# Windowed attention with a routed expert layer: the additive mask on VectorE with the row maximum, in place of mask matmuls on TensorE

## The edit

The mask matmuls go, and with them their operands. A float32 tile `barrier` in SBUF holds the mask with its sign turned (built by GpSimd, spread to six query tiles by ScalarE, its ends set by VectorE). The queries are scaled by the negative factor, so the banks hold negated scores. VectorE makes one `tensor_tensor_reduce` per query tile, three per bank: barrier plus bank, written to a new SBUF tile `masked`, with the row minimum as its second output. ScalarE's exponential reads `masked` with scale -1. TensorE's wait ahead of the next step's scores is for `max_done`, where it was for `exps_done`.

```diff
-    SCALE = 1.0 / math.sqrt(D)
+    SCALE = -1.0 / math.sqrt(D)
...
-            mask = sb("mask", [P, TB, KEYS], F32R)
-            both = sb("both", [P, P], F32R)
+            barrier = sb("barrier", [P, TB, KEYS])
+            masked = [[sb(f"masked{i}{h}", [P, STEP_TILES, KEYS]) for h in range(2)] for i in range(2)]
...
-                    bank = score_ps[(2 * G + h) % 3]
                     for i in range(STEP_TILES):
-                        last = act.activation(prob[G % 2][h][:, i, :], bank[:, i * KEYS:(i + 1) * KEYS], ACT.Exp,
-                                              bias=nmax[G % 2][:, h, i:i + 1])
+                        last = act.activation(prob[G % 2][h][:, i, :], masked[G % 2][h][:, i, :], ACT.Exp,
+                                              bias=nmax[G % 2][:, h, i:i + 1], scale=-1.0)
...
+                act.wait_ge(pool_set, POOL_CONSTS)
+                act.activation(barrier[QT:P, 0, SUMS:KEYS], barrier[0:QT, 0, SUMS:KEYS], ACT.Copy
+                               ).then_inc(barrier_set, 1)
+                act.wait_ge(barrier_set, 1)
+                act.activation(barrier[:, 1:TB, :], barrier[:, 0, :].unsqueeze(1).to_broadcast([P, TB - 1, KEYS]),
+                               ACT.Copy).then_inc(barrier_set, 1)
...
-                def row_max(G, h):
+                def mask(G, h):
+
                     dve.wait_ge(scores_done, G + 1)
+                    if G == 0:
+                        dve.wait_ge(barrier_set, 4)
                     if G >= 2:
                         dve.wait_ge(exps_done, 2 * G - 3 + h)
-                    dve.tensor_reduce(nmax[G % 2][:, h, :],
-                                      score_ps[(2 * G + h) % 3][:, 0:UNIT].rearrange("p (u c) -> p u c", c=KEYS),
-                                      AX.X, ALU.max, negate=True).then_inc(max_done, 1)
+                    bank = score_ps[(2 * G + h) % 3]
+                    for i in range(STEP_TILES):
+                        last = dve.tensor_tensor_reduce(
+                            out=masked[G % 2][h][:, i, :], in0=barrier[:, G % 2 * STEP_TILES + i, :],
+                            in1=bank[:, i * KEYS:(i + 1) * KEYS], scale=1.0, scalar=LOWEST, op0=ALU.add,
+                            op1=ALU.min, accum_out=nmax[G % 2][:, h, i:i + 1])
+                    last.then_inc(max_done, 1)
...
-                def masks(G):
-                    first_tile = G % 2 * STEP_TILES
-                    for h in range(2):
-                        pe.matmul(score_ps[(2 * G + h) % 3][:, 0:UNIT], both[:],
-                                  mask[:, first_tile:first_tile + STEP_TILES, :].rearrange("p u c -> p (u c)"),
-                                  start=True, stop=False, skip_group_check=True)
...
-                                                 start=False, stop=i == STEP_TILES - 1, skip_group_check=True)
+                                                 start=True, stop=True, skip_group_check=True)
...
-                pe.wait_ge(mask_cast, 4)
-                masks(0)
...
-                        pe.wait_ge(exps_done, 2 * G + 1)
-                        masks(G + 1)
+                        pe.wait_ge(max_done, 2 * G + 1)
```

More of the change, by code:

```diff
@@ L51, in build @@
     UNIT_T = STEP_TILES * P
-    SCALE = 1.0 / math.sqrt(D)
+    SCALE = -1.0 / math.sqrt(D)
     assert D == 64 and DM == H * D and B == 2 and TB == 2 * STEP_TILES and P * Q_TOK == S
     assert DC == HP and CAP % P == 0 and KEYS <= P
-    log_b = np.float32(math.log(BLOCK))
-    log_hi = float((log_b.view(np.uint32) & np.uint32(0xFFFFF000)).view(np.float32))
-    log_lo = float(log_b - np.float32(log_hi))
+    LOG_BLOCK = float(np.float32(math.log(BLOCK)))
+    BARRIER = 1e9
+    LOWEST = 3e38
     q_h = q.rearrange("b h s d -> (b h) s d")
@@ L147, in build @@
             x_t = [sb(f"x_t{b}", [P, DC, S]) for b in range(B)]
-            mask32 = sb("mask32", [P, KEYS])
-            outside = sb("outside", [P, EDGE])
-            mask = sb("mask", [P, TB, KEYS], F32R)
-            both32 = sb("both32", [P, P])
-            both = sb("both", [P, P], F32R)
+            barrier = sb("barrier", [P, TB, KEYS])
+            masked = [[sb(f"masked{i}{h}", [P, STEP_TILES, KEYS]) for h in range(2)] for i in range(2)]
             block_mean = sb("block_mean", [NAT, SUMS])
@@ L234, in build @@
             route_set = sem("route_set")
-            mask_cast = sem("mask_cast")
+            barrier_set = sem("barrier_set")
             q_turned = sem("q_turned")
@@ L301, in build @@
             X_STORES = 4
-            POOL_CONSTS = 17
+            POOL_CONSTS = 7
             ROUTE_CONSTS = 10 + NT
@@ L453, in _ @@
                 pool.memset(ident[:], 0.0).then_inc(pool_set, 1)
[L454 to L458, removed]
+                reach = barrier[0:QT, 0, SUMS:KEYS]
+                pool.memset(reach, 0.0).then_inc(pool_set, 1)
@@ L459, in _ @@
+                pool.wait_ge(pool_set, 2)
                 pool.affine_select(out=ident[:], in_=ident[:], compare_op=ALU.not_equal, fill=1.0, base=0,
                                    pattern=[[-1, P]], channel_multiplier=1).then_inc(pool_set, 1)
-                pool.affine_select(out=both32[:], in_=both32[:], compare_op=ALU.not_equal, fill=1.0, base=0,
-                                   pattern=[[-1, P]], channel_multiplier=1).then_inc(pool_set, 1)
-                part = mask32[0:QT, SUMS:KEYS]
@@ L467, in _ @@
-                pool.affine_select(out=part, in_=part, compare_op=ALU.is_ge, fill=-1e9, base=0,
+                pool.affine_select(out=reach, in_=reach, compare_op=ALU.is_ge, fill=BARRIER, base=0,
                                    pattern=[[1, LOCAL]], channel_multiplier=-1).then_inc(pool_set, 1)
[L469 to L473, removed]
@@ L474, in _ @@
-                pool.affine_select(out=part, in_=part, compare_op=ALU.is_ge, fill=-1e9, base=2 * EDGE,
-                                   pattern=[[-1, LOCAL]], channel_multiplier=1).then_inc(pool_set, 1)
[L476 to L487, removed]
@@ L488, in _ @@
-                pool.wait_ge(pool_set, 16)
-                pool.affine_select(out=both32[:], in_=both32[:], compare_op=ALU.not_equal, fill=1.0, base=-95,
-                                   pattern=[[0, P]], channel_multiplier=1).then_inc(pool_set, 1)
-                pool.wait_ge(pool_set, POOL_CONSTS)
-                pool.tensor_copy(both[:], both32[:]).then_inc(mask_cast, 1)
-                pool.tensor_copy(mask[:], mask32[:].unsqueeze(1).to_broadcast([P, TB, KEYS])).then_inc(mask_cast, 1)
@@ L495, in _ @@
[L495 to L498, removed]
+                pool.wait_ge(pool_set, 4)
+                pool.affine_select(out=reach, in_=reach, compare_op=ALU.is_ge, fill=BARRIER, base=2 * EDGE,
+                                   pattern=[[-1, LOCAL]], channel_multiplier=1).then_inc(pool_set, 1)
@@ L500, in _ @@
+                pool.memset(barrier[:, 0, 0:SUMS], -LOG_BLOCK).then_inc(pool_set, 1)
+                pool.memset(block_mean[:], 1.0 / BLOCK).then_inc(pool_set, 1)
+                pool.wait_ge(pool_set, POOL_CONSTS)
                 rows = BLOCK // K_TOK
@@ L819, in _ @@
                 dve.memset(wg[:, :, E:BLOCK], 0.0).then_inc(zeros_set, 1)
+                dve.wait_ge(barrier_set, 2)
+                dve.memset(barrier[0:QT, 0, SUMS:CORE], BARRIER).then_inc(barrier_set, 1)
+                dve.memset(barrier[QT:P, TB - 1, KEYS - EDGE:KEYS], BARRIER).then_inc(barrier_set, 1)
                 def copy_first_q():
@@ L917, in _ @@
                 window_summaries(dve, 0)
-                row_max(0, 0)
-                row_max(0, 1)
+                mask(0, 0)
+                mask(0, 1)
                 copy_even_k(1)
@@ L924, in _ @@
                     if G + 1 < STEPS:
-                        row_max(G + 1, 0)
-                        row_max(G + 1, 1)
+                        mask(G + 1, 0)
+                        mask(G + 1, 1)
                     copy_probs(G, 0)
```

## The program it belongs to

```python
# q, k, v: (2, 8, 768, 64) float32; block 32, window 16
k_sum = k.reshape(B, H, nb, block, D).max(axis=3)          # 24 block summaries per head
v_sum = v.reshape(B, H, nb, block, D).mean(axis=3)
scores_l = scale * np.matmul(q, k.transpose(0, 1, 3, 2))
mask_l = np.abs(pos[:, None] - pos[None, :]) < window
scores_s = scale * np.einsum('bhsd,bhnd->bhsn', q, k_sum) + np.log(block)
scores_l_m = np.where(mask_l, scores_l, -1000000000.0)
scores_all = np.concatenate([scores_l_m, scores_s], axis=-1)
a = np.exp(scores_all - np.max(scores_all, axis=-1, keepdims=True))
a = a / (np.sum(a, axis=-1, keepdims=True) + 1e-09)
return np.matmul(a, np.concatenate([v, v_sum], axis=2))
```

## Where the time went without the edit

| what | before |
|---|---|
| time, median of 3 runs | 219.53 us (219.05 to 219.85) |
| profiled execution: own time / span of the profile | 218.34 us / 216.6 us |
| TensorE (PE) busy | 187.4 us, 87% |
| VectorE (DVE) busy | 121.0 us, 56% |
| ScalarE (ACT) busy | 105.2 us, 49% |
| GpSimd (POOL) busy | 77.8 us, 36% |
| chain that ended last | PE 71%, DMA 11%, DVE 8%, POOL 3%, issue 3%, ACT 2% |

### Its profile

How to read it: one execution, slowest core, us unless ns; L and a number is a source line. 1 busy time by engine, 2 the same in 40 slices (tenths; PEclk the granted TensorE clock), 3 DMA queues, 4 the chain that set the end, 5 groups by cost and what they waited for, 6 DMA issues and landing times.

```text
span 216.6 us, 4960 instructions
## 1 busy us (share of the span) xinstructions
PE 187.4 (87%) x1765; PEld 160.2 (74%) x1765; DVE 121.0 (56%) x264; ACT 105.2 (49%) x238; POOL 77.8 (36%) x149
## 2 busy tenths in 40 slices
PE   0597989999999988660899999999999999999970
PEld 0475868778767766450699988899998889998850
DVE  3547979888858886686744585016487005550000
ACT  2366779879867644205534583134385115441110
POOL 7348755676554430057170001128000116300112
PEclk9999999999999999955589999999999999999995
DMA  5799999989773599928889827615450112300111
GB/s 145 204 197 233 224 126 267 208 183 256 191 171 98 152 371 381 355 92 315 324 310 405 315 98 238 247 52 200 146 186 2 48 48 84 110 0 3 48 48 48
DMA packets 35061, 38.62 MB, mean 178 GB/s; under 512 B 20128, under 2 KB 23712, under 8 KB 35040
## 3 DMA queue, kind: packets, MB, share of 16 engines
q1 hardware_dynamic: 33152, 32.44, 53.2%
q0 software_dynamic: 1680, 5.51, 7.2%
q10 hardware_dynamic: 208, 0.39, 0.6%
HBM read 29.68 MB, written 8.65 MB: 177 GB/s over the span
## 4 chain that ended last, share of the span: by engine, by line
PE 71%; DMA 11%; DVE 8%; POOL 3%; issue 3%; ACT 2%; POOLq 0%; SPq 0%; DVEq 0%
PE h_ps L1323 24%; PE y_ps L1337 23%; PE out_ps L1102 5%; DMA qn<-in_q 4%; PE score_ps L1072 3%; DMA vn<-in_v 3%; PE prob_ps L1086 3%; PE score_ps L1061 2%; PE turn_ps L1042 2%; DMA xg<-x_rows,gather_idx 2%; PE turn_ps L1109 2%; PE x_ps L1299 2%; PE turn_ps L1049 1%; PE turn_ps L1118 1%; DMA out<-y,scatter_idx 1%
## 5 line engine op out<-in xcount | busy, mean ns | idle before, releaser
L645 POOL DMA_INDIRECT out<-y,scatter_idx x9 | 9.0, 998 | 77.1 <-ACT y L788 77.1
L1019 DVE SCALAR_TENSOR_TENSOR h_lo<-h_ps,h_hi 128x384 fp32r<-128x384 f32 x24 | 13.3, 554 | 40.6 <-ACT h_hi L779 40.6
L1323 PE MATMUL h_ps<-x_hi,w_hi 128*128 128x384 f32 x96 | 31.8, 342 | 0.7 <-ACT x_hi L772 0.7
L1323 PE MATMUL h_ps<-x_hi,w_lo 128*128 128x384 f32 x96 | 31.6, 340 | 0.0
L1323 PE MATMUL h_ps<-x_lo,w_hi 128*128 128x384 f32 x96 | 31.6, 340 | 0.0
L1337 PE MATMUL y_ps<-w_hi,h_hi 128*128 128x512 f32 x72 | 28.2, 392 | 0.0
L1337 PE MATMUL y_ps<-w_hi,h_lo 128*128 128x512 f32 x72 | 28.0, 390 | 0.0
L1337 PE MATMUL y_ps<-w_lo,h_hi 128*128 128x512 f32 x72 | 28.0, 389 | 0.0
L693 ACT ACTIVATE prob<-score_ps,nmax 128x118 f32<-128x118 f32 x96 | 25.3, 357 | 2.5 <-DVE nmax L847 2.5
L779 ACT ACTIVATE h_hi<-h_ps 128x384 fp32r<-128x384 f32 x24 | 11.8, 492 | 27.7 <-PE h_ps L1323 27.7
L788 ACT ACTIVATE y<-y_ps,gate_now 128x512 f32<-128x512 f32 x9 | 6.2, 690 | 34.9 <-PE y_ps L1337 34.9
(11 more groups left out here) (174 smaller groups left out, 340.5 us busy)
## 6 DMA issues: line engine op xcount, KB each, us to landing
w_raw<-in_moe_w SPq DMA_DIRECT2D x24, 512.0 KB, 4.7
qn<-in_q SPq DMA_DIRECT2D x8, 384.0 KB, 5.3
vn<-in_v SPq DMA_DIRECT2D x8, 384.0 KB, 4.8
out<-zeros SPq DMA_DIRECT2D x1, 3072.0 KB, 15.3
vwin<-in_v SPq DMA_DIRECT2D x16, 176.0 KB
kn<-in_k SPq DMA_DIRECT2D x7, 384.0 KB, 3.8
x_rows<-x_tok SPq DMA_DIRECT2D x1, 1536.0 KB, 6.7
vwin<-in_v SPq DMA_DIRECT2D x16, 82.5 KB
```

What stands on the lines that cost most here:

```text
L1019: dve.scalar_tensor_tensor(out=h_lo[:, g, :], in0=h_ps[g % 2][:, 0:CAP], scalar=0.0, in1=h_hi[:, g, :].bitcast(F32), op0=ALU.max, op1=ALU. ...
L1323: last = pe.matmul(h_ps[g % 2][:, 0:CAP], a[:, c, g * P:(g + 1) * P], b[:, c, :], start=at == 0, stop=at == DC * 3 - 1)
```

## Timing with the edit

New time over old: 1.0068, so slower.

The changed kernel took 220.74 us in the median of 8 runs (219.92 to 222.53) against 219.29 us (218.17 to 220.41) for the kernel before: a ratio of 1.0068, with a 95% interval of 1.0035 to 1.0102. In a second session on another set of runs (12 against 35) the ratio was 1.0022, 0.9988 to 1.0055. So the first session shows it slower, by 1.45 us in the medians; the second gives 0.5 us more, and its interval takes in no change at all.

A forecast was written before the change was run, and what follows sets the result against it. TensorE and VectorE together were taken to bound the middle of the attention loop, with VectorE becoming the limit. Adding 2.1 us in the loop and 2.0 us at its end to 219.5 us gave 223.6 us, range 219.6 to 228.0.

The forecast's parts named there:

- A pass costs 270 ns, so VectorE's step grows by 0.65 us: Attention loop, VectorE: six 118-column passes at 270 ns, 1.62 us a step, replace maxima of 0.97 us, adding 0.65 us.
- VectorE's step becomes 4.5 us and the loop loses 0.26 us a step: Loop, 33.4 to 68 us: VectorE's 4.41 us plus 0.1 us of hand-overs becomes the limit; 8.2 steps, +2.1 us.
- ScalarE isn't on the path, and reading SBUF may save something: Attention loop: ScalarE reading SBUF might save something but was held to be off the path; no size given.
- The last steps pay 2.0 us, since VectorE already carries the chain there: Attention's end, 68 to 84 us: VectorE already carries the chain; about three steps pay 0.65 us each, +2.0 us.
- The first steps don't count, as the chain hangs on a load of v: Before 31 us: a load of v landing at 28.75 us holds the chain, so saved masks and new passes don't count.
- The expert stage is untouched: Expert stage, outside the attention loop: claimed unaffected by the change, with nothing added to the sum.
- The prediction's other case: Overlapping passes at 200 ns: VectorE's step 4.1 us, loop gains 0.15 us a step, end loses 0.7 us; about 219.0 us.
- At 320 ns a pass: The slow case for VectorE's passes in the attention steps: the whole time would be 228 us; no separate chance given.

## Looking back

### Why the prediction was wrong in size

The direction was right, the size not: 4.1 us longer was forecast, 1.45 us was measured, and the parts came out otherwise. Three stretches are told apart, by when TensorE starts to multiply with the values of v: the loop (step 3's values to step 11's), the last steps (step 11's to step 15's), and all behind. In the first profiles of the two kernels step 3's values start 0.1 us sooner after the change, the loop is 0.5 us shorter, the last steps are 1.0 us longer, and all behind is 1.1 us longer. A pass is one fused add-and-minimum over a query tile, six to a step.

- *A pass costs 270 ns, so VectorE's step grows by 0.65 us.* This is the step that failed. Back to back a pass takes 198 ns, six take 1.19 us, and two row maxima took 0.85 to 0.97 us: 0.22 to 0.34 us more, not 0.65. A pass by itself lasts 272 ns, close to the 281 ns worked out on a line through other instructions; the next one starts 74 ns before it ends.
- *VectorE's step becomes 4.5 us and the loop loses 0.26 us a step.* With the right price it is 3.76 + 0.22 + 0.1 = 4.08 us, under the old 4.24 us a step, and the loop gains. With the window loads of v cut, steps 3 to 11 took 34.13 us against 35.78 us: 0.21 us a step, of the 0.52 us that TensorE gave up. With all loads the changed kernel took 34.3 to 35.3 us, since loads of v land no earlier than before (GpSimd starts on the one that held the loop at 45.9 us, against 44.3 us before) and TensorE now waits for them.
- *ScalarE isn't on the path, and reading SBUF may save something.* Wrong twice. An exponential lasts 380 ns out of SBUF against 357 ns out of PSUM; six took 1.80 us a step against 1.54 to 1.61, and the chain of the changed loop runs through them. The factor of -1 isn't the reason: in one kernel that has it in both, they lasted 380 ns out of SBUF and 353 ns out of PSUM.
- *The last steps pay 2.0 us, since VectorE already carries the chain there.* Right in mechanism, twice too large in size, for the same reason: 17.41 us from step 11 to step 15 against 16.41 us.
- *The first steps don't count, as the chain hangs on a load of v.* Right: step 3's values start at 33.23 us against 33.34 us.
- *The expert stage is untouched.* Its instructions are, but not its time: from the last values to the end the changed kernel took 129.85 and 130.05 us in two profiles, the kernel before 128.79 and 128.94 us.

That the direction came out right is in part luck: the loop, half of the forecast loss, gained instead, and 1.1 us of the loss lies behind the attention, where the sum had nothing. The prediction's other case, 200 ns a pass and 219.0 us, had the price right; it missed by the stretch behind and by a loop that gained 0.5 us with all loads in the first profile, not 1.2. At 320 ns a pass the prediction's own terms give 227 us, not 228.

**The main cause of the measured outcome**, as far as it is shown, is VectorE's longer masking in the last steps, where VectorE carries most of the chain: three maskings, 0.34 us more each, +1.0 us, which takes back what the loop gained from TensorE (0.5 to 1.5 us with all loads). With matmuls and row maxima put back into steps 12 to 15 alone the last steps took 16.41 us again, and with the passes put into those steps alone the kernel before took 17.40 us there. The 1.0 us is sharp: 16.41 to 16.43 us in five profiles of row maxima and 17.39 to 17.41 us in five of passes (17.22 us in a sixth, where matmuls of zeros delay step 11's values). From step 10's values on, which takes in 0.4 us that TensorE gains at step 12's masks, the passes in those steps cost 0.6 us. The whole times go the same way and are too noisy to show it: ratios of 1.0002 (0.9972 to 1.0033) with the passes taken out there, where the changed kernel had 1.0022 (0.9988 to 1.0055) in the same session, and of 1.0021 (0.9999 to 1.0044) with them put in there alone.

That leaves the attention about level (the last values start at 85.94 and 84.96 us in two profiles, against 85.53 and 86.50 us before), and the rest, about 1 us in the profiles, lies behind it. There the granted clock is low from routing into the first expert's products, and it was low for longer: in 106 to 112 us, first before and then after,

```profile
106.00:110.00 4.00, 3.62 (x13) 3.62 (x14) 1.92 (x2) 1.28 (x2) 2.32 (x3) 0.56 0.84 278
110.00:112.00 2.00, 2.00 (x13) 2.00 (x13) 0.89 (x2) 1.44 (x2) 1.70 (x2) 1.00 0.99 375
```

```profile
106.00:110.00 4.00, 3.31 (x12) 2.91 (x11) 2.96 (x4) 2.14 (x3) 1.33 (x3) 0.50 0.90 262
110.00:112.00 2.00, 2.00 (x8) 2.00 (x8) 0.00 (x0) 0.37 (x1) 1.70 (x2) 0.61 0.99 362
```

The clock was at its lower level, 0.50, for 17.1 and 13.7 us in two profiles of the kernel before, and for 20.5 us in both of the changed one. It costs time there: three of the first expert's products take 1.16 us at the lower level (the changed kernel) and 0.68 us at the higher (the second profile of the kernel before, in which the clock was back at 107 us); first that one and then after,

```profile
108.25 0.68 PE L1323 MATMUL h_ps<-x_hi,w_lo 128*128 128x384 f32 x3
```

```profile
108.51 1.16 PE L1297 MATMUL h_ps<-x_hi,w_lo 128*128 128x384 f32 x3
```

Over the nine profiles without matmuls of zeros in routing, the time behind goes with the length of that low stretch: 128.5 and 128.9 us at 13.7 us, 128.8 and 129.1 at 17.1, 129.8 to 130.1 in four at 20.5, 131.2 at 23.9. These are single executions, and the 131.2 us is from the slowest of twelve runs of its kernel. What makes the stretch longer is open. With matmuls of zeros in TensorE's idle time of the last steps the mean clock over the runs was 0.945 as before the change, and the time stayed at a ratio of 1.0057; with those steps back on row maxima the low stretch was 20.5 us all the same. Matmuls of zeros in routing did not hold the clock up. So the clock's share is seen, not shown, and neither is its tie to the change.

### What to carry to other kernels

Price a small instruction that runs in a row by the distance from one start to the next, not by its own length: here 198 ns against 272 ns, which turned a loss in the loop into a gain. When work leaves the busiest engine, look at what stands just behind it on the list, loads among it: of 0.52 us a step that TensorE gave up, at most 0.21 us came through. And look at the stages where the receiving engine already carries the chain: there the whole price was paid, 1.0 us in three steps.

### What the runs showed of the hardware

The fused add-and-minimum is two instructions on VectorE, the second an 83 ns read-out of the minimum that runs beside the next pass and adds nothing to the 198 ns between starts in a row. The Trainium skill, "VectorE: DVE Perf Modes", section "Two Vector instructions with no wait between them", says that an operation that writes out its accumulator is two instructions; the trace agrees, with 96 read-outs for 96 passes.

ScalarE's exponential over 118 columns lasts 23 ns longer from SBUF than from PSUM (380 against 357 ns), and six in a row take 0.19 to 0.26 us longer, 32 to 43 ns each. The Trainium skill, "VectorE: DVE Perf Modes", section "The TRN2 errata — SBUF-src ops pay a fixed extra latency per instruction", gives ScalarE 224 fixed cycles from SBUF and 172 from PSUM at 1.2 GHz, 43 ns apart; the trace agrees in the sign and, for those in a row, about in the size, while the length of one differs by only 23 ns.

TensorE's granted clock stayed at the lower of its two levels, 0.50, from 92 to 98 us in the changed kernel with matmuls of zeros in routing, while the profile has TensorE busy for all of the 6.00 us; a busy TensorE did not bring it back there.

The whole time of either kernel varies by about 3 us from run to run (217.81 to 220.51 us for the kernel before in the second session, 218.64 to 221.64 us for the changed one), more than the effect, while the last steps repeat to 0.02 us: here the trace settles what the times can't.
